# Down products 17 steps behind the up products, with weight sums taken from tile 0's blocks and vector work moved to odd blocks

## What was changed

The down products run 17 steps behind the up products (`LAG` 3, before 2). The sums of layer 1's up weights are all made in the odd stage (24 pieces, before 17 pieces of both kinds), by GpSimd, from the blocks of the tile that the odd stage has loaded, and are not loaded a second time; the low split of the blocks, which overwrites them, follows the sums. The sums of layer 1's down weights come in the first blocks. The preps of layer 2 go four to two blocks, with new steps. The steps of the normalization, which were equally spaced, are listed one by one, with VectorE's parts in odd blocks. In the h work, ScalarE's and GpSimd's parts move by one or two steps, and the low split of part "22" goes from VectorE to GpSimd.

```diff
-LAG = 2
+LAG = 3
 LEFT = 14 + LAG
...
-NORM_AT = (10, 37)
+NORM_STEPS = {
+    "square": (((1, 3), (1, 5), (2, 3), (2, 4), (2, 5), (3, 1), (3, 1)), ((6, 2), (6, 3), (6, 4), (6, 5), (6, 5), (7, 1), (7, 1))),
+    "high": (((3, 3),), ((7, 3),)), "low": (((3, 5),), ((7, 5),)), "sum": (((4, 2),), ((8, 2),)), "root": (((4, 6),), ((8, 6),)),
+    "invert": (((5, 1), (5, 2), (5, 2), (5, 3)), ((9, 1), (9, 2), (9, 2), (9, 2))),
+    "normalize": (((5, 4), (5, 5), (5, 6), (5, 6)), ((9, 3), (9, 4), (9, 5), (9, 5))),
+}
...
-H_LO_DVE = {"S1": 1, "S2": 2, "12": 3, "S4": 4, "22": 5}
-H_LO_POOL = {"11": 1, "S3": 2}
+H_LO_DVE = {"S1": 1, "S2": 2, "12": 3, "S4": 4}
+H_LO_POOL = {"11": 1, "S3": 2, "22": 3}
...
-PREP = [p for f in range(6) for p in up_sums(0, f)] + down_sums(0, 0, 1, 2, 3, 4)
...
+PREP = [p for f in range(FC) for p in up_sums(0, f)] + down_sums(0, *range(FC))
+FROM_ODD, ODD_LOADS = 2 * FC, (24, 25)
...
+PREP_PERIODS = [FC * q + f for q, fs in ((1, range(0, 10, 2)), (2, range(0, 10, 2)), (3, range(0, 10, 2)), (4, (2, 4, 6))) for f in fs]
+def prep_steps():
+    steps = {}
+    for k in range(FROM_ODD, len(PREP)):
+        if k in ODD_LOADS:
+            n, e = 0, k - ODD_LOADS[0]
+            at = (None, 3, 5, 6, 7)
+        elif k < 36:
+            n, e = divmod(k - ODD_LOADS[1] - 1, 2)
+            at = (2, 8, 10, 11, 12)
+        else:
+            (m, nth), e = divmod(k - 36, 4), 0
+            n = PREP_PERIODS[m]
+            at = ((1, None, 6, 8, 10), (1, 5, 7, 9, 11), (2, None, 8, 9, 11), (2, 8, 9, 10, 12))[nth]
+        steps[k] = [None if a is None else 7 * n + a + e for a in at]
+    return steps
...
@@ SyncE, odd stage
+                for k in (2 * f, 2 * f + 1):
+                    store_prep(k)
                 if f == FC - 1:
-                    load_down(DOWN_PAIRS)
-                for k in ODD_PREP_AT[f]:
-                    load_prep(k)
...
+                    for k in ODD_LOADS:
+                        load_prep(k)
...
@@ VectorE, split_up_lo (GpSimd's likewise)
                 dve.wait_ge(wu_hi, f + 1)
+                dve.wait_ge(prep_sums, PREP_SUMS[2 * f])
...
@@ VectorE, blocks
-                    if h_now and i == 5:
-                        split_h_lo(g, "S4")
-                    if h_now and i == 6:
-                        split_h_lo(g, "22")
...
+                    if h_now and i == 6:
+                        split_h_lo(g, "S4")
...
@@ ScalarE, odd stage
-                for k in ODD_PREP_AT[f]:
-                    split_prep_hi(k)
+                if f + 1 < FC:
+                    for k in (2 * f + 2, 2 * f + 3):
+                        split_prep_hi(k)
...
@@ ScalarE, blocks
-                    if h_now and i == 2:
+                    if h_now and i == 3:
                         split_h_hi(g, "S3")
-                    if h_now and i == 3:
+                    if h_now and i == 4:
                         split_h_hi(g, "S4")
                         split_h_hi(g, "22")
-                    if n % 2 and i == 3:
+                    if n % 2 and i == 4:
                         split_h_hi(g + 1, "11")
...
@@ GpSimd
+            def sum_odd_up(f):
+                slot, b = f % ODD_RING, 2 * f % PREP_RING
+                of = lambda name: ow_raw[:, slot, :, 1, BLOCK_AT[name], :]
+                to = lambda name: prep_raw[:, b:b + 2, 1, BLOCK_AT[name], :]
+                pool.wait_ge(ow_loaded[slot], 16 * (f // ODD_RING + 1))
+                for k in (2 * f, 2 * f + 1):
+                    if k >= PREP_RING:
+                        pool.wait_ge(prep_stored[k % PREP_RING], PREP_STORED[k - PREP_RING])
+                pool.tensor_tensor(to("11"), of("12"), of("11"), ALU.subtract).then_inc(prep_sums, 2)
+                pool.tensor_tensor(to("12"), of("22"), of("12"), ALU.subtract).then_inc(prep_sums, 2)
+                pool.wait_ge(prep_sums, 8 * f + 2)
+                pool.tensor_tensor(to("22"), of("22"), to("11"), ALU.subtract).then_inc(prep_sums, 2)
+                pool.wait_ge(prep_sums, 8 * f + 6)
+                pool.tensor_tensor(to("21"), of("21"), to("22"), ALU.subtract).then_inc(prep_sums, 2)
...
             for u in range(POOL_PRODUCTS):
                 scale_probs(u)
-                if u == 1:
-                    split_up_lo(0)
+            sum_odd_up(0)
+            split_up_lo(0)
             split_down_lo(0)
+            sum_odd_up(1)
...
                 if f % 2 == 0 and f:
                     split_down_lo(f // 2)
+                if f + 1 < FC:
+                    split_prep_lo(2 * f + 3)
+                if f + 2 < FC:
+                    sum_odd_up(f + 2)
...
@@ GpSimd, blocks
-                    if h_now and i == 0:
+                    if h_now and i == 1:
                         h_s3(g)
-                    if h_now and i == 1:
+                    if h_now and i == 2:
                         h_s4(g)
-                    if h_now and i == 2:
+                    if h_now and i == 4:
                         split_h_lo(g, "S3")
+                    if h_now and i == 5:
+                        split_h_lo(g, "22")
```

More of the change, by code:

```diff
@@ L63 @@
 down_sums = lambda layer, *steps: [(layer, "d", s, 0, True) for s in steps]
-PREP = [p for f in range(6) for p in up_sums(0, f)] + down_sums(0, 0, 1, 2, 3, 4)
-ODD_PREPS = len(PREP)
-PREP += up_sums(0, 6) + up_sums(0, 7) + down_sums(0, 5) + up_sums(0, 8) + down_sums(0, 6) + up_sums(0, 9) + down_sums(0, 7)
-PREP += up_sums(0, 10) + down_sums(0, 8) + up_sums(0, 11) + down_sums(0, 9, 10, 11)
+PREP = [p for f in range(FC) for p in up_sums(0, f)] + down_sums(0, *range(FC))
+FROM_ODD, ODD_LOADS = 2 * FC, (24, 25)
 for f_ in range(FC):
@@ L70 @@
         PREP += [(1, kind_, f_, c_, False), (1, kind_, f_, c_, True)]
[L71 to L75, removed]
-PREP_RING = 4
-PREP_LOAD, PREP_SUM, PREP_HI, PREP_LO, PREP_STORE = (2, 2), (None, 8), (5, 10), (6, 11), (7, 12)
+PREP_RING = 4
+PREP_PERIODS = [FC * q + f for q, fs in ((1, range(0, 10, 2)), (2, range(0, 10, 2)), (3, range(0, 10, 2)), (4, (2, 4, 6))) for f in fs]
[14 more added lines that the diff above has]
+    return steps
+PREP_STEPS = prep_steps()
+PREP_LOAD, PREP_SUM, PREP_HI, PREP_LO, PREP_STORE = range(5)
 PREP_STORED = [16 * sum(1 + p[4] for p in PREP[k % PREP_RING:k + 1:PREP_RING]) for k in range(len(PREP))]
-PREP_SUMS = [4 * sum(p[4] for p in PREP[:k + 1]) for k in range(len(PREP))]
+PREP_LOADED = [16 * sum(j >= FROM_ODD for j in range(k % PREP_RING, k + 1, PREP_RING)) for k in range(len(PREP))]
+PREP_SUMS = [8 * (k // 2 + 1) if k < FROM_ODD else 4 * sum(p[4] for p in PREP[:k + 1]) for k in range(len(PREP))]
 def down_in(v):
@@ L318, in preps @@
         def preps(n, i, stage):
[L321 to L327, removed]
+            return [k for k, steps in PREP_STEPS.items() if steps[stage] == 7 * n + i]
         def unit_steps(n, i, at):
@@ L334, in unit_steps, with norms @@
             return [EARLY + 2 * UNITS * q + nth for nth, b in enumerate(UNIT_AT) if 7 * b + at == 7 * f + i]
-        def norms(n, i, at):
+        def norms(n, i, what, nth=0):
             q, f = divmod(n, FC)
@@ L341, in norms @@
             ms = [2 * (q - PAIRS + 1) + half for half in range(2 if q < ALL_PAIRS - 1 else 1)]
-            return [(m, half) for half, m in enumerate(ms) if NORM_AT[half] + at == 7 * f + i]
+            return [(m, half) for half, m in enumerate(ms) if NORM_STEPS[what][half][nth] == (f, i)]
         def down_step(n, i):
@@ L513, in _ @@
             for f in range(FC):
+                if f + 1 < 2 * UNITS:
+                    load_qk(UNITS + f + 1)
+                    load_v(UNITS + f + 1)
                 store_odd_up(f)
@@ L541, in _ @@
                     if (n, i) == (0, 3):
-                        load_down(DOWN_PAIRS + 1)
                         store_odd(0)
-                    if i == 1 and n >= 3:
+                    if (n, i) == (1, 3):
+                        load_down(DOWN_PAIRS)
+                    if i == 1 and n >= 2:
                         load_down(DOWN_PAIRS + n - 1)
@@ L708, in down @@
                     if name in H_LO_DVE:
-                        pe.wait_ge(h_lo_dve, 5 * g + H_LO_DVE[name])
+                        pe.wait_ge(h_lo_dve, 4 * g + H_LO_DVE[name])
                     else:
-                        pe.wait_ge(h_lo_pool, 2 * g + H_LO_POOL[name])
+                        pe.wait_ge(h_lo_pool, 3 * g + H_LO_POOL[name])
                 for z, (wp, hp) in enumerate(PASSES):
@@ L789, in _ @@
                         weighted(u)
-                    for m, _ in norms(n, i, 12):
+                    for m, _ in norms(n, i, "sum"):
                         row_squares(m)
@@ L907, in split_h_lo @@
                 j = H_STEP.index(name)
-                of = {"12": h_buf(2 * g + 1, 1), "22": h_buf(2 * g + 1, 0)}.get(name, h_sum[:, j, :])
+                of = h_buf(2 * g + 1, 1) if name == "12" else h_sum[:, j, :]
                 dve.wait_ge(h_hi_done, 7 * g + H_HI[name])
@@ L964, in _ @@
                     divide(u - 1)
```

(63 more changed lines are left out.)

## What the kernel has to compute

```python
scores = scale * q_c @ k_c.T          # chunks of 64 tokens, 8 heads of 64
attn = softmax(scores)
x = (attn @ v_c) as [4608, 512]
for layer in (1, 2):
    if layer == 2:
        x = x / sqrt(mean(x * x) + 1e-6) * rms_g
    g = x @ w_gate
    x = (g * sigmoid(g) * (x @ w_val)) @ w_out
```

## Where the time went without the edit

| what | value |
|---|---|
| time, median of 3 (lowest, highest) | 1758.36 us (1755.55, 1759.67) |
| the profiled execution: its time, its span | 1759.37 us, 1757.6 us |
| TensorE (PE) busy | 1686.9 us, 96% |
| VectorE (DVE) busy | 1252.5 us, 71% |
| GpSimd (POOL) busy | 979.0 us, 56% |
| ScalarE (ACT) busy | 868.1 us, 49% |
| DMA | 454.76 MB, mean 259 GB/s |

### Its profile

How to read it: one execution, slowest core, us unless ns; L and a number is a source line. 1 busy time by engine, 2 the same in 40 slices (tenths; PEclk the granted TensorE clock), 3 DMA queues, 4 the chain that set the end, 5 groups by cost and what they waited for, 6 DMA issues and landing times.

```text
span 1757.6 us, 26808 instructions
## 1 busy us (share of the span) xinstructions
PE 1686.9 (96%) x9379; PEld 1359.2 (77%) x9379; DVE 1252.5 (71%) x1680; ACT 868.1 (49%) x1435; POOL 979.0 (56%) x826
## 2 busy tenths in 40 slices
PE   7897999999999999999999999999999999999999
PEld 5676777777777778777877777787878787888787
DVE  5455677777768777778887878777877787766711
ACT  5664566547555667544544544443444344434311
POOL 3547666755458355776678676655565556533200
PEclk9998999999999999999999999999999999999999
DMA  7989899689987998789878987675567556655662
GB/s 281 353 314 322 297 321 299 223 283 333 304 265 241 328 299 285 245 309 316 269 243 299 330 282 236 221 252 189 189 222 252 188 189 207 242 189 189 232 228 85
DMA packets 265189, 454.76 MB, mean 259 GB/s; under 512 B 14560, under 2 KB 125152, under 8 KB 263904
## 3 DMA queue, kind: packets, MB, share of 16 engines
q1 hardware_dynamic: 265056, 453.04, 75.6%
HBM read 358.62 MB, written 94.37 MB: 258 GB/s over the span
## 4 chain that ended last, share of the span: by engine, by line
PE 54%; DVE 15%; issue 7%; DMA 2%; POOL 1%; SPq 0%; ACT 0%; DVEq 0%
PE up_b L682 13%; PE up_e L682 9%; PE up_a L682 8%; PE dn_b L713 7%; PE dn_e L713 5%; PE dn_a L713 5%; DVE acc L930 4%; DVE h_lo L914 4%; PE up_e L723 2%; DVE h_sum L898 2%; PE up_a L723 2%; DMA prep_raw<-wu_in 1%; DVE xraw L945 1%; DVE x_lo L871 1%; DVE kp L939 1%
## 5 line engine op out<-in xcount | busy, mean ns | idle before, releaser
L682 PE MATMUL up_b<-x_hi,wu 128*128 128x512 f32 x1152 | 404.0, 391 | 2.8 <-DVE h_even L881 2.0
L682 PE MATMUL up_e<-x_hi,wu 128*128 128x512 f32 x768 | 275.4, 399 | 2.0 <-POOL x_lo L1383 2.0
L682 PE MATMUL up_a<-x_hi,wu 128*128 128x512 f32 x768 | 267.7, 389 | 0.8 <-DMA wu<-wu_kept 0.8
L682 PEld LDWEIGHTS up_b<-x_hi,wu 128*128 128x128 f32 x1152 | 216.3, 188 | 53.1 <-DVE h_even L881 5.0
L713 PE MATMUL dn_b<-h_hi,wd 128*128 128x512 f32 x576 | 226.3, 393 | 6.8 <-DVE h_lo L914 6.5
L930 DVE TENSOR_TENSOR acc<-dn_b,acc 128x512 f32<-128x512 f32 x256 | 175.1, 684 | 72.2 <-PE dn_b L713 71.5
L682 PE MATMUL up_b<-x_lo,wu 128*128 128x512 f32 x576 | 224.5, 390 | 0.0
L1407 POOL TENSOR_TENSOR h_lo<-h_even,h_hi 128x512 fp32r<-128x512 f32 x48 | 65.0, 1353 | 262.7 <-ACT h_hi L1180 262.7
L930 DVE TENSOR_TENSOR acc<-dn_e,acc 128x512 f32<-128x512 f32 x176 | 120.3, 684 | 120.5 <-PE dn_e L713 120.4
L1388 POOL TENSOR_TENSOR h_even<-gate,h_even 128x512 f32<-128x512 f32 x96 | 140.0, 1467 | 74.0 <-DVE h_even L886 59.8
L682 PEld LDWEIGHTS up_e<-x_hi,wu 128*128 128x128 f32 x768 | 144.6, 188 | 35.0 <-issue 2.4
(11 more groups left out here) (239 smaller groups left out, 3670.6 us busy)
## 6 DMA issues: line engine op xcount, KB each, us to landing
wu<-wu_kept SPq DMA_DIRECT2D x96, 1024.0 KB, 6.1
wu<-wu_kept SPq DMA_DIRECT2D x96, 768.0 KB, 7.9
wd<-wd_kept SPq DMA_DIRECT2D x108, 512.0 KB, 5.4
wd<-wd_kept SPq DMA_DIRECT2D x96, 384.0 KB, 6.9
wu_kept<-prep SPq DMA_DIRECT2D x96, 256.0 KB, 2.9
prep_raw<-wu_in SPq DMA_DIRECT2D x72, 256.0 KB, 6.9
wu_kept<-ow SPq DMA_DIRECT2D x12, 1024.0 KB, 6.4
wd_kept<-prep SPq DMA_DIRECT2D x48, 256.0 KB, 2.9
```

What stands on the lines that cost most here:

```text
L682: mm = pe.matmul(up_ps[BANK_OF[i]][:, :], wu[:, slot, c, wp, W_AT[i], :], (x_hi, x_lo)[xp][:, i, c, :], start=OPENS[i] and c == 0 and z == ...
```

## Forecast, written ahead of the run

The prediction took TensorE, busy 96% of the span, as the bound: 1758 - 20 (waits for h) - 11 (tile 0's stage) = 1727, and 1730 us with a little kept for new waits; range 1717 to 1748 us.

## Measured

Run time went up by 1.6%.

The changed kernel takes 1786.51 us (median; 1785.23 to 1787.03), the kernel before 1757.9 us beside it: the ratio is 1.0163, 95% interval 1.0145 to 1.018. It is 28.6 us slower.

A forecast was written before the change was run, and what follows sets the result against it.

The forecast's parts named there:

- a change which leaves the matmuls as they are can only take back idle time: Whole kernel: TensorE is busy 96% of the span and its matmuls stay, so only idle time and clock can be regained.
- 3 us kept for new waits: Whole kernel: a small allowance for new waits, taking the summed 1727 us to the predicted 1730 us.
- two parts of h are made later: Block loop: S4 and part 22 are made later, so their slack hardly grows despite the extra step of lag.
- One more step of lag gives some 20 of the 25 us of waits for h back: Block loop: early h parts gain about 2.1 us each, recovering some 20 of 25 us TensorE waits for VectorE's low halves.
- 11 us net from tile 0's stage: Tile 0's stage: sums from the tile already there need no reloading DMA; 11 us net gain after extra pieces and GpSimd delay.
- The way to the other side that was named: Tile 0: GpSimd's sums and 7 extra stores delay 12 steps by 3 us each, 1769 us; slower by over 0.2%: 0.09.

## Looking back

### Why the prediction was wrong

The forecast was 1730 us, 28 us faster; the kernel took 1786.5 us, 28.6 us slower. The step that failed is the premise that a change which leaves the matmuls as they are can only take back idle time, with 3 us kept for new waits: the moved steps made 60 us of new waits. The main cause is one part of the change that the forecast did not count (it noted only that two parts of h are made later): GpSimd's two sums of h come a step later, behind its long operations on x. With these two sums alone put back, the changed kernel took 1742.4 us, 44.1 us less and faster than before; with them made late in the kernel before (and two splits of x ahead of them), that went from 1757 to 1789.2 us at lag 16, and from 1769.3 to 1802.9 us at lag 17.

- *The mechanism.* S4, the second of these sums, needs a product of VectorE. As long as S4 stood ahead of the x operations, GpSimd waited for that product with empty hands (1.28 us late in a pair of the kernel before, 87.0 us in 37 waits over its run), and the product took 0.68 us. With S4 behind them, GpSimd runs a 2.79 us sum of x meanwhile, and VectorE's product, both of whose inputs lie in SBUF, took 2.83 us and ended 0.55 us after GpSimd's sum. Over the run the product's mean went from 718 to 1234 ns. GpSimd's idle time shielded VectorE's product. The Trainium skill bears on this on its page "SBUF — State Buffer", in "Who interferes with whom": "A DVE instruction with two SBUF inputs contends with a GpSimd instruction that reads SBUF". The trace agrees with the 2.83 us against 0.68 us; and VectorE's gathers (the additions of a finished part of the down product to acc), which have one input in PSUM, never took longer than 0.693 us in 256 instructions from bank b. That the two engines hold each other up is read from these times; that the place of the sums decides the time is shown by the runs.
- *How it reaches TensorE.* At lag 17, part 4 of the down product's seven falls on step 0 of a block, and in VectorE's order its gather, which frees PSUM bank b, stands behind the three h operations; part 6, two steps later, needs the bank. TensorE waited 53.5 us for these gathers. With the gather alone set ahead of the h operations, these waits were 1.2 us and the kernel took 1742.6 us, though the h operations stayed long. At lag 16, in the kernel before with late sums, the cost came in by another way: the waits for VectorE's low halves of h rose from 25.1 to 52.7 us. The forecast looked at when h is needed and not at what else moves in VectorE's order when the lag changes.
- *The clock on top.* Behind a wait of 4.69 us the granted clock is 0.50, the lower level of 1.2 GHz, for the 2 us from 1466 us on, and nine matmuls take 3.75 us instead of about 2.1. The waits for acc differ by 28.6 us between the changed kernel and the one with the sums put back, the times by 44.1; the mean granted clock is 0.984 against 0.993, and 0.009 of 1783 us, an estimate of 16 us, is about the rest.
- *"One more step of lag gives some 20 of the 25 us of waits for h back": right for the waits, wrong for the time.* None of them is in the list after. But the lag alone, in the kernel before, cost 12.5 us: 26.0 us of waits for acc came in place of 25.1 us for h, and attention's waits for VectorE's qv went from 3.6 to 9.6 us. With GpSimd's sums put back the changed kernel still waits 24.9 us for acc, and its trace is 18.0 us shorter than the one before with tile 0's stores 15.2 us earlier, so all that comes after them gained only some 3 us of the 20. In the changed kernel lag 17 is the better one all the same: with lag 16 it took 1814.0 us, 27.5 us more.
- *"11 us net from tile 0's stage": right.* Its stores begin 14.4 us earlier in this pair of traces. The traces of the other kernels show how far that scatters: four with the old stage begin these stores between 171.5 and 177.0 us, four with the new one between 161.9 and 163.4 us, 11.2 us apart in the mean. The waits for split weights (6.9 us) and most of those for x in attention (9.7 to 0.9 us) went; 6.5 us came back as TensorE's first wait for GpSimd's low half of x, 8.5 us after 2.0. TensorE comes to that product 18.5 us earlier and GpSimd's split is done only 12.1 us earlier. The sums of x ahead of it stand one step of the stage later than before, which may be why; that was not tried by itself.
- *The way to the other side that was named*, GpSimd holding up each of tile 0's 12 steps for 1769 us, did not come. GpSimd was the right engine, but the place was the end of every pair but the last: 45.1 of the 53.5 us. (The forecast's own terms, 31 us recovered against 36 lost, would have made that 1763 us.)
- *The sum.* "A little kept for new waits" was 3 us. The waits that the moved steps made were 60 us (53.5 for acc, 6.5 for x) and the clock about 16 by the estimate above: that is the term that was mis-sized. Without the late sums the change is worth -14.4 us (1742.4 against 1756.8), of which tile 0's stage, by the mean above, accounts for some 11.

### What to carry to other kernels

When GpSimd and VectorE share a stretch, look at which long GpSimd operation can run while VectorE's critical two-input operations run; a wait of GpSimd in front of such an operation may be what protects VectorE, and moving a step of GpSimd "where there is time" can take it away. When the lag between two chains in one queue changes, write the new order down for every engine and see which short operation that frees a buffer now stands behind a longer group. A large rearrangement is best timed part by part: here one part of two lines cost 44 us and hid a gain of 14.

### What was not expected of the hardware

A wait of TensorE can cost more than its length, and its length alone does not tell when. Behind the 4.69 us wait of the changed kernel, and behind the 2.57 us wait of the kernel with the sums put back, the windows read (stretch, length, busy time of TensorE's matmuls and weight loads, VectorE, ScalarE and GpSimd with their instructions, granted clock, DMA share, GB/s):

```profile
1464.00:1466.00 2.00, 0.38 (x1) 0.36 (x2) 2.00 (x3) 1.00 (x2) 1.32 (x2) 0.95 0.00 0
1466.00:1468.00 2.00, 2.00 (x6) 1.53 (x5) 2.00 (x3) 0.12 (x1) 2.00 (x2) 0.50 0.01 4
1468.00:1470.00 2.00, 2.00 (x7) 1.58 (x7) 2.00 (x2) 0.43 (x1) 1.16 (x1) 0.70 0.47 151
```

```profile
1424.00:1426.00 2.00, 0.00 (x0) 0.00 (x0) 2.00 (x3) 1.43 (x3) 0.71 (x2) 1.00 0.08 28
1426.00:1428.00 2.00, 1.85 (x8) 1.56 (x9) 2.00 (x4) 0.64 (x2) 2.00 (x2) 1.00 0.02 4
```

After the first the clock falls to 0.50 for a while, after the second it stays at 1.00. So shortening that wait by 2.1 us was worth more than 2.1 us. But two waits of one length, 2.84 us each, ending at 361.25 and at 1498.90 us of the changed kernel, went apart:

```profile
361.00:363.00 2.00, 1.75 (x8) 1.45 (x9) 2.00 (x4) 0.74 (x2) 1.01 (x1) 1.00 0.00 0
1501.00:1503.00 2.00, 2.00 (x6) 1.52 (x6) 1.01 (x2) 0.60 (x1) 0.00 (x0) 0.50 0.70 205
```

The second of them follows 33 us behind the 4.69 us wait, the first behind one of 2.05 us. What decided it is not shown by these runs.
